# Placing the tokens of rounds two and three before the next labels, and longer rests between the routing steps of later rounds

**Profiler page.** How to read it: one execution, slowest core, us unless ns; L and a number is a source line. 1 busy time by engine, 2 the same in 40 slices (tenths; PEclk the granted TensorE clock), 3 DMA queues, 4 the chain that set the end, 5 groups by cost and what they waited for, 6 DMA issues and landing times.

```text
span 916.0 us, 18575 instructions
## 1 busy us (share of the span) xinstructions
PE 850.5 (93%) x6801; PEld 770.5 (84%) x6801; DVE 501.2 (55%) x1733; ACT 413.9 (45%) x1178; POOL 433.5 (47%) x442
## 2 busy tenths in 40 slices
PE   3788999999999999999999999967989999999995
PEld 2677888889898989888898998954978888999994
DVE  4856657666566566666665642346776766311111
ACT  5866555455444444554544422113343434555531
POOL 5588433323333233333233222204858687899741
PEclk9999999999999999999999999976999999999998
DMA  6344111111110101111110001005435454555501
GB/s 197 120 143 140 36 58 35 35 42 35 41 36 18 58 19 35 59 36 36 41 36 24 1 2 40 1 24 186 161 124 181 126 177 141 182 191 201 164 27 34
DMA packets 35497, 74.31 MB, mean 81 GB/s; under 512 B 4816, under 2 KB 5072, under 8 KB 35408
## 3 DMA queue, kind: packets, MB, share of 16 engines
q1 hardware_dynamic: 31088, 62.76, 21.1%
q0 software_dynamic: 3072, 9.44, 3.2%
q10 hardware_dynamic: 1248, 0.93, 0.3%
HBM read 63.68 MB, written 9.44 MB: 80 GB/s over the span
## 4 chain that ended last, share of the span: by engine, by line
PE 80%; DVE 11%; issue 2%; ACT 2%; POOL 2%; DMA 1%; ACTq 0%; SPq 0%; DVEq 0%; POOLq 0%
PE bank L591 20%; PE bank L578 20%; PE bank L706 10%; PE bank L723 9%; PE bank L557 6%; PE bank L546 4%; PE bank L533 3%; PE bank L630 3%; DVE reach L972 2%; PE bank L606 1%; PE bank L687 1%; DVE hot L1020 1%; DVE prob L898 1%; DMA w_raw<-moe_w_out 1%; DVE prob L886 1%
## 5 line engine op out<-in xcount | busy, mean ns | idle before, releaser
L1084 POOL TENSOR_TENSOR h_lo<-hid,h_hi 128x256 fp32r<-128x256 f32 x144 | 106.3, 738 | 317.0 <-ACT h_hi L781 316.9
L781 ACT ACTIVATE h_hi<-hid 128x256 fp32r<-128x256 f32 x144 | 60.0, 417 | 262.5 <-PE bank L591 251.9
L1056 POOL TENSOR_TENSOR w_lo<-ew_stage,w_hi 128x512 fp32r<-128x512 f32 x126 | 158.5, 1287 | 23.1 <-ACT w_hi L818 22.6
L919 DVE TENSOR_SCALAR hid<-bank,alpha 128x256 f32<-128x256 f32 x144 | 69.4, 482 | 148.1 <-PE bank L578 145.9
L591 PE MATMUL bank<-wo_hi,h_hi 128*128 128x512 f32 x288 | 114.2, 397 | 0.0
L591 PE MATMUL bank<-wo_hi,h_lo 128*128 128x512 f32 x288 | 113.5, 394 | 0.0
L591 PE MATMUL bank<-wo_lo,h_hi 128*128 128x512 f32 x288 | 112.7, 391 | 0.0
L578 PE MATMUL bank<-x_hi,wi_hi 128*128 128x256 f32 x576 | 94.7, 287 | 0.0
L578 PE MATMUL bank<-x_hi,wi_lo 128*128 128x256 f32 x576 | 92.7, 283 | 0.0
L578 PE MATMUL bank<-x_lo,wi_hi 128*128 128x256 f32 x576 | 92.7, 283 | 0.0
L578 PEld LDWEIGHTS bank<-x_hi,wi_hi 128*128 128x128 f32 x576 | 84.9, 190 | 7.9
(11 more groups left out here) (146 smaller groups left out, 1945.5 us busy)
## 6 DMA issues: line engine op xcount, KB each, us to landing
ew_stage<-moe_w SPq DMA_DIRECT2D x64, 512.0 KB, 3.7
raw<-qkv SPq DMA_DIRECT2D x40, 384.0 KB, 3.0
y_rows<-w_raw SPq DMA_DIRECT2D x18, 256.0 KB, 2.0
w_raw<-moe_w_in SPq DMA_DIRECT2D x16, 256.0 KB, 3.3
w_raw<-moe_w_out SPq DMA_DIRECT2D x16, 256.0 KB, 2.8
bias<-c_bias ACTq DMA_DIRECT2D x1, 768.0 KB, 6.2
xg<-y_rows,tok_idx POOLq DMA_INDIRECT x24
result<-o_row,tok_idx POOLq DMA_INDIRECT x24, 4.0
```

Source lines behind the costliest of these rows:

```text
L781: s.activation(h_hi[:, n % 2, :], hid[:, n % 2, :], ACT.Copy).then_inc(h_hi_done, 1)
L919: step(v.tensor_scalar(hid[:, k, :], h, 0.0, alpha[:, f:f + 1], ALU.min, ALU.mult))
L1056: eng.tensor_sub(half_of(w1_lo, w2_lo, n, h), ew_stage[:, n % NSTAGE, h * D:(h + 1) * D], half_of(w1_hi, w2_hi, n, h)).then_inc(signal, 1)
L1084: g.tensor_sub(h_lo[:, n % 2, :], hid[:, n % 2, :], h_hi[:, n % 2, :]).then_inc(h_lo_done, 1)
```

**Timings so far.**

- time, median of 3 runs: 921.08 us (920.71 to 924.91)
- profiled execution: its time, its span: 918.47 us, 916.0 us
- TensorE busy: 850.5 us (93%)
- VectorE busy: 501.2 us (55%)
- ScalarE busy: 413.9 us (45%)
- GpSimd busy: 433.5 us (47%)
- granted TensorE clock, mean of the span: 0.976
- chain that ended last: PE 80%, DVE 11%, issue 2%, ACT 2%, POOL 2%

**Reference program.**

```python
def _moe2_ref(x, w_gate, w1, w2):
    N, D = x.shape                       # 2304, 512
    E = w_gate.shape[1]                  # 8 experts
    cap = N // E                         # 288 tokens each
    logits = x @ w_gate
    flat = logits.flatten()
    order = np.argsort(-flat)            # greedy: highest logit first
    assigned = -np.ones(N, dtype=np.int64)
    counts = np.zeros(E, dtype=np.int64)
    for idx in order:
        tok, e = (int(idx) // E, int(idx) % E)
        if assigned[tok] >= 0 or counts[e] >= cap:
            continue
        assigned[tok] = e
        counts[e] += 1
        if (assigned >= 0).all():
            break
    out = np.zeros((N, D), dtype=np.float32)
    for e in range(E):
        mask = assigned == e
        h = np.maximum(x[mask] @ w1[e], 0.0)
        out[mask] = h @ w2[e]
    return out.astype(np.float32)
```

**Modification.** The order of items in the expert plan changes; no instruction is added or dropped. Rounds 1 and 2 now issue their "place" and gather three groups after the one-hot, where they stood two groups (round 1) or four groups (round 2) after the label of the next round. Round 3 and later keep theirs behind the next label. The rests before the counts grow: by one group at the two low levels of round 2; from round 3 on by three groups at low levels, where one more rest is also put ahead of "next" at every level. The rest of the high levels of those rounds before the count stays at one more.

```diff
     def route(k):
+        ease = (0, 0, 0) if k < 2 else (0, 1, 0) if k == 2 else (1, 3, 1)
         put("label", k)
         late = 4 if k > 2 else 2
         yield from rest(late)
-        if k > 1:
+        if k > 3:
             place(k - 1)
         yield from rest(WAIT_LABEL - late)
         for lev in range(LEVELS if k < E - 1 else 0):
             put("reach", k, lev)
-            yield from rest(WAIT_REACH + (k > 2 and lev < NHIGH))
+            yield from rest(WAIT_REACH + ease[0 if lev < NHIGH else 1])
             put("count", k, lev)
-            yield from rest(WAIT_FULL)
+            yield from rest(WAIT_FULL + ease[2])
             put("next", k, lev)
...
         for part in range(2):
             yield
             put("hot", k, part)
-        if k in (0, E - 1):
-            yield from rest(WAIT_HOT if k else 0)
+        if k in (0, 1, 2, E - 1):
+            yield from rest(0 if k == 0 else 3 if k < 3 else WAIT_HOT)
             place(k)
         yield from rest(WAIT_TOKENS)
```

**Forecast.** TensorE sets the end, so only its idle time during the search can be gained: -2.5 - 0.7 + 1.2, or about -2.0 us, with up to one more for less crowding; 921.1 - 2.7 = 918.4 us, range 914.5 to 922.2.

**After the run.** The kernel needs nearly the same time, 0.5% more.

The changed kernel takes 923.98 us (median of 15 runs, 922.38 to 928.95); the kernel before took 919.98 us in the same comparison (15 runs, 917.04 to 925.06). The ratio is 1.005, with a 95% interval of 1.0034 to 1.0065: it is slower by half a per cent. The profiled execution took 923.8 us with a span of 922.0 us; that of before had a span of 916.0 us.

What follows compares the result with a forecast made beforehand.

Steps and rivals of the forecast that it cites:

- The waits for xgT_lo come from turns at an expert's boundary: Expert matmuls' 2.2 us of waits for xgT_lo, left out of the sum, with perhaps 0.5 us either way.
- The prediction's count of groups: In the expert plan: the rounds end later, yet still ahead of their weights and rows; no time given.
- The strongest way to the other side: Labels of rounds 2 and 3 hit next expert's turns; xgT_lo and e_lo waits double from 2.2 us: about 922.5 us.
- Waits for the comparison: Counts waiting for VectorE's comparison, 3.6 us in nine waits; longer rests take about 2.5 us of them.
- for full_e: Threshold matmul waiting for full_e, 1.0 us; one more group ahead in later rounds takes 0.7 us of it.
- 1.2 us more of waiting for the one-hot in rounds 1 and 2: Token product only three groups behind one-hot halves that keep VectorE busy 2.01 us: about 1.2 us more waiting.
- Up to one more for less crowding of VectorE around the labels: On VectorE around the labels: a further gain of up to one us from less crowding.

**Why the prediction was wrong.**

The prediction was 918.4 us, with a range of 914.5 to 922.2 and a chance of 0.07 for slower by over 0.5%. The measured time is 923.98 us, against 919.98 before, slower by a ratio of 1.005 (1.0034 to 1.0065). A gain of 2.7 us was forecast and a loss of 4.0 came.

**Main cause.** A turn transposes a quarter of the next expert's gathered rows; VectorE then makes the low half, xgT_lo, and the expert's first matmul waits for it. The change moves the one-hot of round 3 and the label of round 4 on VectorE to just ahead of the last two turns of the third expert. They hold up xgT_lo, TensorE waits 3.96 us for it where it waited 1.17, and it then runs about 5 us at half clock. With only the rests of round 3 shifted so that these steps fall elsewhere, the changed kernel took 919.85 us, as much as before (ratio 0.9993, 0.9972 to 1.0013). With these steps pushed to that place in the kernel before, by 20 groups of TensorE work (a few matmuls each), it took 926.36 us (ratio 1.0057, 1.0030 to 1.0084), with a wait of 3.95 us. The winner steps of round 2, which the change moves ahead of the last turns of the second expert, do the same there on a smaller scale.

**"The waits for xgT_lo come from turns at an expert's boundary, which the change doesn't move directly; I leave them": this is the step that failed.** It is true that the turns stay where they were. But a wait at a fixed place depends on what stands ahead of it in VectorE's list, and the change moves all of that: the winner of round 2 by five groups, the one-hot of round 3 by twenty. In place of "0.5 us either way" these waits rose from 2.2 us, all at the starts of the second and third expert, to 8.5, of which 6.3 fall at the same two places (2.37 and 3.96; the profile gives the 2.37 to another engine). The prediction's count of groups only asked whether rows and weights still arrive in time, which they did.

**The strongest way to the other side was named and under-priced.** The prediction gave shifted labels of rounds 2 and 3 that fall on the turns of the next expert, with the waits for xgT_lo and e_lo doubled, as 922.5 us. The mechanism is right, though the steps that fell there were the winner of round 2, the one-hot of round 3 and the label of round 4, and the waits for xgT_lo rose nearly fourfold while those for e_lo stayed near 1.2 us in all (1.5 before). Missing is its second half, the clock. With the same wait filled by matmuls whose result nobody reads, the stretch at clock 0.51 behind it read 1.00; the kernel took 922.09 us in place of 923.98, a difference that the spread of the runs doesn't clear. The Trainium skill says in "TensorE: Matmul & The Clock Gate" (Part 1: The HAM clock gate) that the array's clock is gated to half, 1.2 GHz, when it stands idle, and comes back with activity. The trace agrees: a granted clock of 0.50 and 0.51 behind the two waits of 2.4 and 4.0 us, 1.00 where the longer one was filled.

**Waits for the comparison, expected to shrink by 2.5 of 3.6 us, and for full_e by 0.7 of 1.0: right, and a little too low.** After the change neither wait appears. The longer rests alone took 917.94 us, faster than before by a ratio of 0.9971 (0.9953 to 0.9990).

**1.2 us more of waiting for the one-hot in rounds 1 and 2: the sign right, the place half wrong.** In those two rounds the waits rose from 0.86 us to 1.47 (0.97 and 0.50), by 0.6. In all they rose by 2.1 us, from 0.9 to 3.0; the other 1.5 belong to rounds 4 and 5, whose placement the change leaves alone but whose neighbours on VectorE it shifts. The placement alone took 923.84 us with 4.1 us of these waits, and in its profile two pairs of them were followed by half clock; its ratio of 1.0025 (0.9997 to 1.0053) leaves open how much of its loss is real. They are not the main cause in the changed kernel: with both boundaries cleared, 4.1 us of them stood in the profile of a kernel that took 913.69 us.

**"Up to one more for less crowding of VectorE around the labels":** of this the sum took 0.7 us, and no row stood behind it. The runs show the opposite of less crowding, a label and a one-hot ahead of the last turns.

**The second boundary.** The winner steps of round 2 made the wait of 2.4 us at the second expert. Moved behind the turns as well, they leave a wait of 1.11 us, and the kernel took 913.69 us, faster than before by a ratio of 0.9934 (0.9896 to 0.9973; five runs, 913.56 to 920.33). The longer rests were a gain that the collisions ate.

**What to carry to other kernels.**

Where one engine's list holds two kinds of work, a steady one that feeds the bottleneck and a slack one laid between, a shift of the slack work is judged by what it lands on: list the few places where the bottleneck waits for that engine with nothing else to do (here the last turns ahead of an expert), and see which long items stand within a few groups ahead of them after the shift. Price such a collision as the wait plus the slow clock behind it (here 2.8 us of longer wait and about 2.4 us lost to half clock). And where the profile blames one engine for a wait, look whether another instruction ended in the same tenth of a microsecond: the 2.4 us given to POOL's w_lo were VectorE's. Comparing a stretch of the trace that holds the changed part alone helps too: from ScalarE's first e_hi to its last the kernel before took 257.6 us and the changed one 263.8, while the time ahead of it varied by up to 4 us between profiled executions (first e_hi at 640.8 to 644.8 us).

**What the runs showed of the hardware.**

A single wait of 2.4 us (at the second expert of the changed kernel) was followed by half clock. Several short waits in a row could be enough: in the run with the longer rests alone, waits of 1.44 and 1.17 us, 2 us apart, were followed by this window:

```profile
709.00:716.00 7.00, 6.38 (x47) 5.95 (x48) 2.00 (x7) 1.98 (x5) 6.20 (x6) 0.51 0.44 127
```

They are not always enough. In the kernel before, waits of 0.98 and 1.02 us, also 2 us apart (before 672.6 and 674.4 us), were not followed by half clock, nor was the one of 1.17 us at 713.8 us. The same pair of waits for the one-hot, 0.6 us each and 1 us apart, was followed by half clock in the run with the placement alone (at 792 us) and not in the changed kernel (at 806 us). So a short wait doesn't settle the clock behind it. What decides was not tested.

Half-clock stretches also fall differently from one execution to another in the same code. Both kernels are the same up to 600 us, and yet the windows of 20 to 40 us read, after and then before:

```profile
20.00:40.00 20.00, 13.40 (x83) 10.93 (x81) 16.73 (x62) 16.53 (x50) 12.20 (x11) 0.74 0.37 99
```

```profile
20.00:40.00 20.00, 14.33 (x83) 12.00 (x83) 16.30 (x62) 16.41 (x49) 11.85 (x11) 1.00 0.31 97
```

This pair cost nothing by the time the experts began: the first e_hi starts at 641.1 us after and 641.2 before. Other profiled executions, whose code up to there is the same, reached it as late as 644.8 us. Runs of one kernel spread over 8 us (917.04 to 925.06 us for the kernel before), and up to 4 of them can lie ahead of the experts; what makes them was not tested.
